# Turning q and k in 32x32 blocks on VectorE from the fifth pair of heads on

## What was changed

The first four pairs (`NF = 4`) are handled as before. From the fifth on, no tile of q or k goes over TensorE. The DMA puts each 32x32 block (32 tokens by 32 dimensions) at the partitions where its dimensions will lie: four transfers for each of q and k of a pair, in rows of 128 B where they were of 256 B. One VectorE instruction for q and one for k (`turn_q`, `turn_k`) then turns all 4 x 18 blocks from SBUF to SBUF. These stand at the places of `keep_q` and `keep_k` in `PLAN`, and ScalarE does nothing for q there any more. `qk_blocks` lies in the memory of `qk_in`. The scale moves out of the eviction of q into the mask, which becomes a multiply and add, and into the constants of the pooled softmax. `PLAN` is in a new order throughout, shown here by its first lines; it has the same number of `warm` stages of each length.

```diff
...
-    load_q.0 load_k.0 load_c.0 warm.9 flip_q.0 keep_q.0 load_q.1 pool_q.0 warm.3 flip_k.0 keep_k.0 load_k.1 pool_k.0
-    warm.3 score.0.0 load_vg.0 load_vw.0 score.0.1 mask.0.0 top_l.0.0 score_d.0 mask.0.1 exp_l.0.0 flip_q.1 top_l.0.1
...
+    load_q.0 warm.9 load_k.0 load_vg.0 load_c.0 flip_q.0 warm.3 keep_q.0 load_q.1 pool_q.0 flip_k.0 load_c.1 pool_v.0
+    warm.3 keep_k.0 load_k.1 pool_k.0 score.0.0 score.0.1 mask.0.0 score_d.0 top_l.0.0 load_vg.1 mask.0.1 exp_l.0.0
...
@@ -227,6 +225,9 @@
     DR = LT + DG
 
     PQ = 8
+
+    NF = 4
+    DB = 32
 
     UW = 4
     PB = D // P
@@ -324,7 +325,9 @@
         astage = sb("astage", [P, PB, CT])
         scratch_at = top[0]
 
+        qk_at = top[0]
         qk_in = sb("qk_in", [QT, 2, NT, 2, Dh])
+        qk_blocks = nc.alloc_sbuf_tensor_at("qk_blocks", [P, 2, S], F32, offset=qk_at)
         v_win = [sb(f"v_win{u}", [KW, NL, 2, Dh]) for u in range(2)]
         v_grp = sb("v_grp", [DT, 2, 2 * FACTOR * Dh])
         v_pool = [sb(f"v_pool{u}", [DT, 2, 2, Dh]) for u in range(2)]
@@ -533,15 +536,43 @@
         @block.sync
         def _(sp):
 
+            def blocks(x, n, h, d):
+                heads = x.rearrange("b (c two) s d -> (b c) two s d", two=2)
+                return heads[n][h].rearrange("(t p) d -> p t d", p=DB)[:, :, DB * d:DB * d + DB]
+
+            def block_rows(which, h, d):
+                first = Dh * h + DB * d
+                return qk_blocks[first:first + DB, which, :].rearrange("p (t d) -> p t d", d=DB)
+
             def load_q(n):
-                at_least(sp, q_flipped, n)
+                if n < NF:
+                    at_least(sp, q_flipped, n)
+                    for h in range(2):
+                        sp.dma_start(qk_in[:, 0, :, h, :], q_v[n][h]).then_inc(q_loaded, 16)
+                    return
+                if n == NF:
+                    sp.wait_ge(q_flipped, NF)
+                    sp.wait_ge(k_flipped, NF)
+                else:
+                    sp.wait_ge(q_kept, n)
                 for h in range(2):
-                    sp.dma_start(qk_in[:, 0, :, h, :], q_v[n][h]).then_inc(q_loaded, 16)
+                    for d in range(2):
+                        sp.dma_start(block_rows(0, h, d), blocks(q, n, h, d)).then_inc(q_loaded, 16)
 
             def load_k(n):
-                at_least(sp, k_flipped, n)
+                if n < NF:
+                    at_least(sp, k_flipped, n)
+                    for h in range(2):
+                        sp.dma_start(qk_in[:, 1, :, h, :], k_v[n][h]).then_inc(k_loaded, 16)
+                    return
+                if n == NF:
+                    sp.wait_ge(q_flipped, NF)
+                    sp.wait_ge(k_flipped, NF)
+                else:
+                    sp.wait_ge(k_kept, n)
                 for h in range(2):
-                    sp.dma_start(qk_in[:, 1, :, h, :], k_v[n][h]).then_inc(k_loaded, 16)
+                    for d in range(2):
+                        sp.dma_start(block_rows(1, h, d), blocks(k, n, h, d)).then_inc(k_loaded, 16)
 
             def load_vg(n):
                 at_least(sp, v_pooled, n)
@@ -713,7 +744,7 @@
             def flip_p(n, g):
 
                 pe.wait_ge(l_normed, 2 * n + g + 1)
-                if n + 1 < NP:
+                if n + 1 < NF:
                     pe.wait_ge(k_kept, n + 2)
                 else:
                     pe.wait_ge(pd_kept, n)
@@ -1054,13 +1085,13 @@
                 act.wait_ge(q_flipped, n + 1)
                 at_least(act, scored, 2 * n)
                 at_least(act, q_pooled, n)
-                nc.scalar.mul(halves(0), T[:, :, 0:HS], SCALE).then_inc(q_kept, 1)
+                nc.scalar.copy(halves(0), T[:, :, 0:HS]).then_inc(q_kept, 1)
 
             def exp_d(n):
                 act.wait_ge(d_negated, n + 1)
                 for i in range(NG3):
                     last = nc.scalar.activation(probd[n % 2][:, i], pooled_scores(n)[:, i], ACT.Exp,
-                                                bias=ntop_d[n % 2][:, i:i + 1], scale=1.0 / FACTOR**2,
+                                                bias=ntop_d[n % 2][:, i:i + 1], scale=SCALE / FACTOR**2,
                                                 accum_out=sums[n % 2][:, NL + i, 0:1])
                 last.then_inc(d_exped, 1)
 
@@ -1168,7 +1199,7 @@
             nc.scalar.activation(ntop_d[0][:, 0:1], mean_of[:, 0:1], ACT.Exp)
             act.wait_ge(consts_set, 8)
             for name, *args in PLAN:
-                if name == "keep_q":
+                if name == "keep_q" and args[0] < NF:
                     keep_q(*args)
                 elif name == "exp_d":
                     exp_d(*args)
@@ -1270,6 +1301,18 @@
         @block.vector
         def _(dve):
 
+            def turn_q(n):
+                dve.wait_ge(q_loaded, 32 * NF + 64 * (n - NF + 1))
+                dve.wait_ge(scored, 2 * n)
+                dve.wait_ge(q_pooled, n)
+                nc.vector.transpose(qkT[:, 0, :], qk_blocks[:, 0, :]).then_inc(q_kept, 1)
+
+            def turn_k(n):
+                dve.wait_ge(k_loaded, 32 * NF + 64 * (n - NF + 1))
+                dve.wait_ge(scored, 2 * n)
+                dve.wait_ge(k_pooled, n)
+                nc.vector.transpose(qkT[:, 1, :], qk_blocks[:, 1, :]).then_inc(k_kept, 1)
+
             def keep_k(n):
                 dve.wait_ge(k_flipped, n + 1)
                 at_least(dve, scored, 2 * n)
@@ -1295,15 +1338,16 @@
                 if n == 0 and g == 0:
                     dve.wait_ge(band_in, 16)
                 dve.wait_ge(scored, 2 * n + g + 1)
-                nc.vector.tensor_tensor(prob[n % 2][:, group(g)].rearrange("p t k -> p (t k)"),
-                                        SC[:, g, 0:KW * len(TILES[g])],
-                                        band[:, group(g)].rearrange("p t k -> p (t k)"), ALU.add).then_inc(masked, 1)
+                nc.vector.scalar_tensor_tensor(prob[n % 2][:, group(g)].rearrange("p t k -> p (t k)"),
+                                               SC[:, g, 0:KW * len(TILES[g])], SCALE,
+                                               band[:, group(g)].rearrange("p t k -> p (t k)"), ALU.mult, ALU.add
+                                               ).then_inc(masked, 1)
 
             def top_d(n):
                 dve.wait_ge(d_scored, n + 1)
                 nc.vector.tensor_reduce(pooled_tops(n), pooled_scores(n), AX.X, ALU.max).then_inc(d_topped, 1)
                 dve.wait_ge(d_topped, n + 1)
-                nc.vector.tensor_scalar(ntop_d[n % 2][:], pooled_tops(n), -1.0 / FACTOR**2, None,
+                nc.vector.tensor_scalar(ntop_d[n % 2][:], pooled_tops(n), -SCALE / FACTOR**2, None,
                                         ALU.mult).then_inc(d_negated, 1)
 
             def top_l(n, g):
@@ -1535,8 +1579,12 @@
             nc.vector.memset(sind[:], 0.0).then_inc(consts_set, 1)
             dve.wait_ge(consts_set, 8)
             for name, *args in PLAN:
-                if name == "keep_k":
+                if name == "keep_k" and args[0] < NF:
                     keep_k(*args)
+                elif name == "keep_k":
+                    turn_k(*args)
+                elif name == "keep_q" and args[0] >= NF:
+                    turn_q(*args)
                 elif name == "pool_k":
                     pool_k(*args)
                 elif name == "pool_q" and args[0] < PQ:

```

More of the change, by code:

```diff
@@ L92 @@
[L92 to L146, removed]
@@ L152 @@
-    split.2.3 pool_k.12 norm_l.11.1 weigh.10.1 score.12.0 join.10.1 load_vw.12 keep_p0.11 score.12.1 fold.10
-    score_d.12 expand.2.4 top_d.12 load_k.13 mask.12.0 exp_d.12 load_vg.13 top_l.12.0 flip_p.11.1 load_q.13
-    contract.2.3 keep_p1.11 relu.2.4 split.2.4 flip_pd.11 mask.12.1 expand.2.5 fold_d.2.0 keep_pd.11 pooled.11
-    relu.2.5 weigh.11.0 contract.2.4 keep_up.11 exp_l.12.0 join.11.0 split.2.5 top_l.12.1 weigh.11.1 expand.2.6
-    join.11.1 fold.11 flip_q.13 relu.2.6 contract.2.5 keep_q.13 load_q.14 split.2.6 fold_d.2.1 flip_k.13 fold_q.2.0
@@ L162 @@
-    contract.2.7 turn.2.1 pool_q.13 flip_p.12.1 keep_acc.2 seq.2.2.1 keep_p1.12 flip_pd.12 keep_qs.2.2 store_acc.2
-    mix.2.2 seq.2.3.0 keep_pd.12 load_k.14 split.3.0 seq.2.3.1 load_vg.14 load_vw.13 expand.3.1 keep_qs.2.3 mix.2.3
-    flip_q.14 relu.3.1 score.13.0 split.3.1 load_q.15 score.13.1 mask.13.0 score_d.13 keep_q.14 contract.3.0 top_d.13
-    pool_q.14 mask.13.1 exp_d.13 top_l.13.0 flip_k.14 mix_p.2.2 expand.3.2 keep_k.14 load_k.15 exp_l.13.0 top_l.13.1
-    pooled.12 invert.13.0 weigh.12.0 norm_l.13.0 score.14.0 keep_up.12 pool_v.14 relu.3.2 join.12.0 score.14.1
@@ new lines @@
+    warm.3 keep_k.0 load_k.1 pool_k.0 score.0.0 score.0.1 mask.0.0 score_d.0 top_l.0.0 load_vg.1 mask.0.1 exp_l.0.0
+    load_w2.0.0 flip_q.1 top_l.0.1 load_vw.0 top_d.0 warm.4 keep_q.1 invert.0.0 exp_d.0 norm_l.0.0 pool_q.1 flip_k.1
+    warm.3 pool_v.1 keep_k.1 load_k.2 exp_l.0.1 pool_k.1 score.1.0 score.1.1 mask.1.0 round_w2.0.0 invert.0.1
```

(72 more changed lines are left out.)

83 lines of the change are left out of this document (36 added, 47 removed).

## The computation

```python
# q, k, v: (4, 8, 576, 64) fp32
scale = 1 / sqrt(64)
q_d, k_d, v_d = means of q, k, v over groups of 4 tokens           # 144 tokens
out_d = softmax(scale * q_d @ k_d.T) @ v_d
out_local = softmax(where(|i - j| < 4, scale * q @ k.T, -1e9)) @ v
x = (repeat(out_d, 4) + out_local) as (4, 576, 512)
# then: u = x + real(fft2(x)); u + relu(norm(u) @ w_ch1) @ w_ch2
# then: relu(x @ w_in), a 3-tap convolution over tokens, a sigmoid gate, @ w_out
```

## Where the time went without the edit

| | before |
|---|---|
| time, median of 3 runs | 804.82 us (804.41 to 805.31) |
| span of the profiled execution | 802.6 us |
| PE (TensorE) busy | 791.8 us, 99% |
| DVE (VectorE) busy | 440.0 us, 55% |
| ACT (ScalarE) busy | 295.0 us, 37% |
| POOL (GpSimd) busy | 273.8 us, 34% |
| DMA packets | 79086, of them 60176 under 512 B |
| transposes of q and k on TensorE (line 674) | 192; by stretches of 40 us from the start: 48, 42, 30, 12, 24, 24, 12 |
| DMA share in the same stretches | 0.84, 0.62, 0.32, 0.26, 0.43, 0.32, 0.10 |

### One profiled run, no edit

The page is one execution under the profiler, slowest core; times in us unless marked ns, Lnnn a source line. Parts: engine busy times, 40 slices in busy tenths (PEclk is TensorE's granted clock), DMA queues, the critical chain, the costliest instruction groups (busy, mean ns, idle before and its releaser), DMA issues.

```text
span 802.6 us, 15132 instructions
## 1 busy us (share of the span) xinstructions
PE 791.8 (99%) x6020; PEld 706.7 (88%) x6020; DVE 440.0 (55%) x832; ACT 295.0 (37%) x851; POOL 273.8 (34%) x363
## 2 busy tenths in 40 slices
...
GB/s 179 224 189 120 92 61 50 67 93 93 16 133 19 49 85 53 1 44 88 2 220 3 34 58 8 1 66 0 66 1 1 2 53 1 66 1 2 53 1 66
DMA packets 79086, 47.36 MB, mean 59 GB/s; under 512 B 60176, under 2 KB 69416, under 8 KB 79016
## 3 DMA queue, kind: packets, MB, share of 16 engines
...
## 4 chain that ended last, share of the span: by engine, by line
PE 89%; POOL 5%; DMA 2%; DVE 1%; ACT 1%; issue 1%; SPq 0%; DVEq 0%; POOLq 0%; ACTq 0%
PE banks L919 17%; PE banks L898 17%; PE banks L1016 13%; PE banks L1033 12%; PE banks L860 7%; PE banks L876 7%; PE banks L819 4%; PE banks L688 2%; PE banks L761 2%; PE banks L788 1%; PE banks L674 1%; PE banks L721 1%; PE banks L745 1%; PE banks L707 1%; PE banks L733 1%
## 5 line engine op out<-in xcount | busy, mean ns | idle before, releaser
L1463 DVE SCALAR_TENSOR_TENSOR hw<-banks,hw 128x512 fp32r<-128x512 f32 (+1 forms) x40 | 25.5, 638 | 143.0 <-ACT hw L1160 143.0
L898 PE MATMUL banks<-unw,w1bH 128*128 128x512 f32 (+1 forms) x320 | 90.7, 368 | 0.0
L919 PE MATMUL banks<-hw,w2bH 128*128 128x512 f32 (+1 forms) x320 | 90.7, 368 | 0.0
L1160 ACT ACTIVATE hw<-banks 128x512 fp32r<-128x512 f32 (+1 forms) x40 | 22.2, 555 | 148.7 <-PE banks L898 148.6
L1016 PE MATMUL banks<-x2H,wiL 128*128 128x288 f32 x256 | 75.4, 295 | 0.0
L1016 PE MATMUL banks<-x2L,wiH 128*128 128x288 f32 x256 | 75.4, 295 | 0.0
L1016 PE MATMUL banks<-x2H,wiH 128*128 128x288 f32 x256 | 75.4, 294 | 0.0
L1821 POOL TENSOR_TENSOR accw<-accw,rstd_bc 128x512 f32<-128x512 f32 (+1 forms) x20 | 23.2, 1184 | 130.7 <-DVE accw L1480 50.5
L898 PEld LDWEIGHTS banks<-unw,w1bH 128*128 128x128 f32 x320 | 58.1, 189 | 10.0
L919 PEld LDWEIGHTS banks<-hw,w2bH 128*128 128x128 f32 x320 | 58.0, 189 | 10.0
L898 PE MATMUL banks<-unw,w1bL 128*128 128x512 f32 (+1 forms) x160 | 58.9, 368 | 0.0
...
## 6 DMA issues: line engine op xcount, KB each, us to landing
...
```

The source lines that it names most:

```text
L898: last = nc.tensor.matmul(wide_bank(m)[:, width(k)], w[wp][:, t, P * m:P * m + P], unw[:, SLOT[t], xp, width(k)], start=(t == 0 and i == 0 ...
L919: last = nc.tensor.matmul(acc_bank(d)[:, width(k)], w[wp][:, m, P * d:P * d + P], h_wide(p)[:, m % 2, xp, width(k)], start=(m == 0 and i = ...
L1160: nc.scalar.activation(h_wide(p)[:, m % 2, 0, cols], wide_bank(m)[:, cols], ACT.Relu).then_inc(hwH_ok, 1)
L1463: nc.vector.scalar_tensor_tensor(h[:, m % 2, 1, cols], wide_bank(m)[:, cols], 0.0, h[:, m % 2, 0, cols].bitcast(F32), ALU.max, ALU.subtrac ...
```

## Expected

The prediction took TensorE, busy for 99% of the span, to bound the kernel. Gains of 8.5 us behind 80 us and 1.7 us between 40 and 80 us gave 804.8 - 10.2 = 794.5 us, range 790 to 800 us.

## On the chip

The kernel needs nearly the same time, 0.38% less.

The changed kernel took 802.22 us (median of 6 runs, 800.73 to 803.77) against 805.17 us of the kernel before (804.41 to 805.91). The ratio is 0.9962 with a 95% interval of 0.9950 to 0.9973: faster by 3.1 us, where the forecast took off 10.2 us. The span of the profiled execution is 800.5 us, 2.1 us less than before.

What follows compares the result with a forecast made beforehand.

Steps and rivals of the forecast that it cites:

- What a group costs: On TensorE, one group of six transposes was said to cost 0.44 to 0.53 us; 24 groups make 10.6 to 12.7 us.
- Where TensorE is the limit, and should come back in full: Behind 80 us, some 17 groups taken off TensorE should come back in full: 17 x 0.5 = 8.5 us.
- half of the seven between 40 and 80 us: Between 40 and 80 us, turns of q add 2.5 us to VectorE with 4.1 us free; about half counted, 1.7 us.
- at most 0.56 us of 40 idle: From 80 us on, TensorE was said to leave at most this much idle, being busy for 99% of the span.
- The sum itself: Whole kernel: 804.8 - 10.2, given as 794.5 us.
- the named threat: Scores of pairs 5 to 8 wait for loads with twice the packets and a full VectorE: about 808 us; chance of slower 0.06.
- the 0.7 us assumed: On VectorE between 40 and 80 us, an added turn of q was taken to cost about 0.7 us a pair.

## Looking back

### Why the prediction was right in its direction and wrong in its size

**The main cause.** The kernel became faster by 3.1 us because TensorE has 24 groups of six transposes less. It gained no more because the half of these groups that lies in the first 146 us gave nothing back, other engines and loads standing close behind TensorE there, and because the new order made the opening late by about as much as the other half gave. Two runs and the trace of the changed kernel show it. With five of the six transposes of each group left out of the kernel before, and nothing else changed, the time fell by 6.0 us (ratio 0.9925), but the tenth pair's pooled scores started at 145.65 us, where they had started at 145.67 us. With only the opening of the new order put into the kernel before, the time rose by 5.6 us (ratio 1.0070), and the third pair's pooled scores started at 31.85 instead of 26.40 us (about 1 us of it was there at the first pair's, as in a run with the old opening). In the changed kernel they start at 31.02 us, ahead of its first load in four parts (34.22 us), and the ninth pair's are 5.7 us late (107.91 instead of 102.20 us). From there to the last pair's it gains 6.3 us and behind them 1.5 us more, which makes the 2.1 us by which its profiled span is shorter.

**What a group costs: right where it came back.** It was forecast as 0.44 to 0.53 us, read from the distance of the starts around one group. Behind 146 us, 60 transposes less moved the last pair's pooled scores forward by 5.07 us: 0.51 us per group.

**"Where TensorE is the limit, and should come back in full": this step failed.** The 17 groups behind 80 us were counted in full, 8.5 us, and half of the seven between 40 and 80 us, 1.7 us, because TensorE was 96% to 99% busy in those stretches. But a high busy share did not mean that nothing else stood close behind. With the transposes left out, TensorE's busy time fell from 38.59 to 36.73 us between 40 and 80 us and from 39.44 to 37.62 us between 80 and 120 us, with the other engines about as busy as before, and it idled instead: of its waits, the one for VectorE at 118 us was 0.87 us where there had been none above 0.1 us. The 12 groups ahead of 146 us brought nothing and the 12 behind it 0.51 us each. That makes 6.1 us for the change (an estimate, 12 x 0.51), or 7.2 us by the share of the whole run (6.0 x 24 / 20), not 10.2 us. The claim that TensorE leaves at most 0.56 us of 40 idle from 80 us on was read from one stretch only; between 360 and 400 us it idles 0.63 us, in one wait for VectorE, and between 760 and 800 us 1.88 us. The sum itself, 804.8 - 10.2, gives 794.6 us and not 794.5 us.

**The new order was taken as neutral: a term left out of the sum.** Its opening issues pooled values and a part of the weights ahead of q of the third pair. TensorE waits 1.04 us for that q at 21 us, with its clock then at 0.50 until 28 us, and again from 36 to 42 us after a gap of 1.00 us. In the kernel before, this opening alone costs 5.6 us. The sum 805.2 - 7.2 + 5.6 = 803.6 us comes within 1.4 us of the measured 802.2 us. The order and the new handling of q and k do not simply add, however: the changed kernel in the old order took 804.1 us, more than in the new one. There the loads of the fourth and fifth pairs, in four parts each, held up the windows of v (issued at 36.39 instead of 33.70 us), TensorE waited and slowed down at 42 us, and at 122 us it waited 1.73 us for VectorE. So the named threat, loads and a busy VectorE, does hold TensorE up in the old order. How much each of the two costs there was not separated.

**In the new order the named threat was not the loss.** A turn takes 0.77 us, near the 0.7 us assumed. With the turns cut to 32 of 576 columns, the changed kernel took 802.4 us; with rows of 256 B, two transfers for four and 79085 packets instead of 107501, it took 802.1 us. Neither differs from 802.2 us by more than the runs scatter.

**What in the opening costs the time is open.** Filler matmuls that held the clock at 1.00 up to 40 us did not gain (803.4 us), though they take time of TensorE themselves. An earlier load of q with a later load of weights did not either (805.6 us): each wait that was removed was followed by another, and twice GpSimd had been waiting for a load of v before it (2.3 us in the changed kernel, 3.65 us with the fillers). No run put the old opening into the changed kernel without making a new wait at the joint.
